# Padding every on-chip buffer of an attention and expert kernel to multiples of 128 bytes

## The edit

Two kinds of rest are placed. A helper, `in_lines`, takes the place of the plain placing of most buffers: behind each buffer whose size, rounded up to 32 bytes, is not a multiple of 128 bytes, it places an unused buffer for the difference. An unused buffer of 96 bytes is placed at the right end before the expert weights. Buffers of the routing's early context keep the plain placing. No instruction is added or removed.

```diff
+LINE = 128
...
         def keep(name, shape, dt=F32):
-            return top.enter_context(nc.sbuf_tensor(name, shape, dt))
+            return in_lines(top, nc, name, shape, dt)
...
         with ExitStack() as weights:
+            weights.enter_context(nc.sbuf_tensor("wexp_rest", [P, 24], F32, side="right"))
             d.wexp = weights.enter_context(nc.sbuf_tensor("wexp", [P, 2, 2, 2, d.KD * d.F1], F32R, side="right"))
...
+def in_lines(ctx, nc, name, shape, dt):
+
+    x = ctx.enter_context(nc.sbuf_tensor(name, shape, dt))
+    size = -(-mybir.dt.size(dt) * prod(shape[1:]) // 32) * 32
+    rest = -size % LINE
+    if rest:
+        ctx.enter_context(nc.sbuf_tensor(name + "_rest", [P, rest], mybir.dt.uint8))
+    return x
...
         def sb(name, shape, dt=F32):
-            return ctx.enter_context(nc.sbuf_tensor(name, shape, dt))
+            return in_lines(ctx, nc, name, shape, dt)
```

More of the change, by code:

```diff
@@ L17 @@
 from contextlib import ExitStack
+from math import prod
 import concourse.bass as bass
```

## The program it belongs to

```python
scores = scale * np.matmul(q, k.transpose(0, 1, 3, 2))
decay = cum[:, :, :, None] - cum[:, :, None, :]
scores = np.where(causal, -1000000000.0, scores + decay)
...
x = attention output, as (2304, 512)
for e in range(E):
    mask = expert_idx == e
    h = np.maximum(x[mask] @ w1[e], 0.0)            # 512 -> 1024
    out[mask] = gate_w[mask, None] * (h @ w2[e])    # 1024 -> 512
...
h = np.maximum(np.maximum(x @ w1, x @ w2), x @ w3)  # 512 -> 768
return (h @ w_out).astype(np.float32)               # 768 -> 512
```

## Baseline

| what | value |
|---|---|
| time, median of 3 runs | 879.99 us (879.72 to 880.33) |
| the profiled execution: time, span of its trace | 880.69 us, 878.9 us |
| TensorE matmuls (PE) busy | 861.0 us, 98% |
| TensorE weight loads (PEld) busy | 780.6 us, 89% |
| VectorE (DVE), ScalarE (ACT), GpSimd (POOL) busy | 418.2, 353.1, 268.9 us |
| granted TensorE clock, mean | 0.996 of full speed |
| L1465, experts, 512 columns: high rows into m_psH, m_psY | 401 and 402 ns each, x400 each |
| L1717, output up, 384 columns | 339 ns each, x288 |
| L1717, output down, 512 columns | 389 ns each, x108 |

### Its profile

One profiled execution on the slowest core, in us unless ns is written; L12 is line 12 of the kernel. 1 busy time (PEld: TensorE's weight loads), 2 busy tenths in 40 slices (PEclk: granted clock), 3 DMA queues, 4 the chain that ended last, 5 costly groups with the idle time before them and its releaser, 6 DMA issues.

```text
span 878.9 us, 16950 instructions
## 1 busy us (share of the span) xinstructions
PE 861.0 (98%) x5129; PEld 780.6 (89%) x5130; DVE 418.2 (48%) x925; ACT 353.1 (40%) x684; POOL 268.9 (31%) x277
## 2 busy tenths in 40 slices
PE   8999999999889999999999999999999999999998
PEld 7999999999768888888888888799999999999997
DVE  5777777778867644718974000145131312213121
ACT  4666666676745344334433443233211212121111
POOL 4433333544265554546554433301010100000000
PEclk8999999999999999999999999999999999999999
DMA  6556557874465634536664110333010100000001
GB/s 170 139 150 164 152 149 193 242 205 121 131 239 162 209 107 168 155 120 226 208 194 160 36 48 25 104 101 108 37 37 37 27 22 25 1 36 1 37 1 37
DMA packets 53272, 98.44 MB, mean 112 GB/s; under 512 B 23721, under 2 KB 27177, under 8 KB 53233
## 3 DMA queue, kind: packets, MB, share of 16 engines
q1 hardware_dynamic: 46336, 80.36, 31.0%
q0 software_dynamic: 3440, 11.27, 4.3%
q10 hardware_dynamic: 3456, 6.29, 1.9%
HBM read 79.67 MB, written 18.24 MB: 111 GB/s over the span
## 4 chain that ended last, share of the span: by engine, by line
PE 94%; DMA 2%; DVE 1%; ACT 1%; issue 1%; POOL 0%; SPq 0%; ACTq 0%; DVEq 0%
PE m_psY L1465 16%; PE m_psH L1465 15%; PE o_psU L1717 9%; PE o_psU L1719 9%; PE o_psU L1718 9%; PE psO L900 7%; PE psT L878 5%; PE psS L855 3%; PE o_psD L1719 3%; PE o_psD L1718 3%; PE o_psD L1717 3%; PE psS L856 2%; PE psO L895 2%; PE m_psT L1492 2%; PE psT L910 2%; DMA rows<-x_dram,token_at 1%
## 5 line engine op out<-in xcount | busy, mean ns | idle before, releaser
L1465 PE MATMUL m_psH<-wexp,m_x_high 128*128 x400 | 103.7, 401 | 1.1 <-ACT m_x_high L1401 1.0
L1360 POOL TENSOR_TENSOR m_h_low<-hT,m_h_high 128x512 fp32r<-128x512 f32 x48 | 78.7, 1662 | 76.2 <-ACT hT L1413 76.1
L1465 PE MATMUL m_psY<-wexp,m_h_high 128*128 x400 | 99.8, 402 | 0.9 <-ACT m_h_high L1412 0.9
L746 ACT ACTIVATE prob<-negs,rowmin 128x128 f32<-128x128 f32 (+2 forms) x144 | 83.4, 580 | 40.3 <-DVE rowmin L579 21.7
L1717 PE MATMUL o_psU<-x_high,wb_high 128*128 128x384 f32 x288 | 97.5, 339 | 0.0
L1719 PE MATMUL o_psU<-x_high,wb_low 128*128 128x384 f32 x288 | 96.3, 334 | 0.0
L1718 PE MATMUL o_psU<-x_low,wb_high 128*128 128x384 f32 x288 | 96.2, 334 | 0.0
L994 DVE TENSOR_TENSOR wexp<-raw,wexp 128x1024 fp32r<-128x1024 f32 x60 | 92.0, 1537 | 1.9
L1465 PEld LDWEIGHTS m_psY<-wexp,m_h_high 128*128 128x128 f32 x400 | 73.6, 189 | 17.4 <-issue 1.2
L1465 PEld LDWEIGHTS m_psH<-wexp,m_x_high 128*128 128x128 f32 x400 | 73.4, 188 | 17.2 <-issue 1.5
L1298 DVE CAST wexp<-raw 128x1024 fp32r<-128x1024 f32 x56 | 53.1, 949 | 67.4 <-PE m_psY L1465 65.8
(11 more groups left out here) (204 smaller groups left out, 1822.0 us busy)
## 6 DMA issues: line engine op xcount, KB each, us to landing
raw<-in_w SPq DMA_DIRECT2D x64, 512.0 KB, 4.8
qk_raw<-in_qk SPq DMA_DIRECT2D x64, 288.0 KB, 4.2
ys_dram<-y ACTq DMA_DIRECT2D x24, 256.0 KB, 2.0
vT_sb<-in_vT SPq DMA_DIRECT2D x16, 288.0 KB, 3.8
raw<-in_wf SPq DMA_DIRECT2D x6, 768.0 KB, 4.6
v_sb<-in_v SPq DMA_DIRECT2D x32, 128.0 KB, 2.6
out_rows_dram<-out_rows SPq DMA_DIRECT2D x16, 256.0 KB, 2.0
x_dram<-xall SPq DMA_DIRECT2D x3, 768.0 KB, 5.6
```

Of the source, the lines that this page charges most:

```text
L746: nc.scalar.activation(prob[b][:, 0:keys_of[b]], negs[b][:, :], ACT.Exp, bias=rowmin[b][:, :], scale=-1.0).then_inc(exp_done, 1)
L1360: nc.gpsimd.tensor_tensor(hl[:, half, :], hT[:, half, :], hh[:, half, :].bitcast(F32), ALU.subtract).then_inc(h_lo, 1)
L1465: return nc.tensor.matmul(out, rows[:, c, :], cols, start=start, stop=stop)
```

## On the chip

New time over old: 0.9927, so faster.

The kernel with the change takes 874.64 us (median of 18 runs, 872.52 to 879.49); the kernel before, run beside it, takes 880.85 us (18 runs, 879.72 to 884.19). The ratio is 0.9927, 95% interval [0.9916, 0.9939]: 0.7% faster, about 6.2 us.

What follows compares the result with a forecast made beforehand. The prediction took TensorE to bound the kernel and the change to alter only matmul spacing, whose extra it held independent of address: 880 - 0 = 879.9 us, range 856 to 881.5 us.

Steps and rivals of the forecast that it cites:

- TensorE bounds the kernel, and the other engines do not matter: Whole kernel: TensorE busy 861.0 of 878.9 us; some per cent gained or lost by other engines or transfers stays off the path.
- The extra is thus there at aligned addresses too, and I take it as a cost of such a matmul and its weight load, whatever the address. The sum is then 0 us: Expert and output stages: 21 and 13 ns a matmul beyond its columns taken as independent of address, so gain 0 us.
- one interval of 0.23 us between attention matmuls: Scores' matmul on aligned operands, 512 columns and 66 rows: next start after 0.23 us, 17 ns above its columns.
- 42 us if all extras came from the addresses: Expert and output stages: 1,200 x 21 ns + 1,296 x 13 ns would go if addresses caused all extras.
- the strongest way to the other side: Expert and output stages: extras mostly from reads beginning inside a 128-byte line; half of 42 us goes, about 859 us; "good chance".
- the rival: Expert and output matmuls: reads inside a 128-byte line cost most extras; half of 42 us goes; faster by over 0.2% given 0.31.
- the sum of 0: Whole kernel: matmul spacing unchanged by the moved addresses, gain 0 us, forecast 879.9 us.
- the likeliest case, no change: Whole kernel: time within 0.2% of before, chance 0.62.
- The chance of 0.31 for faster: Whole kernel: chance 0.31 that the change makes it faster by over 0.2%.

## Afterwards

### Why the prediction missed the gain

The main cause of the measured outcome: the 96 unused bytes put the experts' weights, the moving operand of 1,200 matmuls of 512 columns, at a multiple of 128 bytes, and each matmul then starts 4 to 5 ns sooner after the last, on average. A tile of 48 such matmuls went from 12.547 to 12.333 us with those 96 bytes alone (0.214 us, 4.5 ns each, 5.3 us over 25 tiles; ratio 0.9943 [0.9924, 0.9961]), and to 12.293 us with the whole change (0.254 us, 6.3 us over 25 tiles; 874.64 us beside 880.85). With all other buffers moved and the expert weights left where they were, the ratio was 0.9990 [0.9972, 1.0008]. With the expert weights moved by as little as 32 or 64 bytes, to a place that is still no multiple of 128, it was 0.9985 [0.9967, 1.0004] and 0.9997 [0.9982, 1.0012], so it is the multiple and not the move.

**TensorE bounds the kernel, and the other engines do not matter: held.** TensorE was busy for 861.0 us before and 857.9 us after. Nor does the spacing follow the load that VectorE and the transfers put on the memory. In the kernel before these two windows of the expert stage differ threefold in VectorE's work and twofold in the transfers' (columns: window, length, then busy us and instructions of PE, PEld, DVE, ACT, POOL, then clock, DMA share, GB/s):

```profile
350.00:450.00 100.00, 100.00 (x480) 81.74 (x479) 65.61 (x54) 39.55 (x72) 54.64 (x40) 1.00 0.53 174
450.00:550.00 100.00, 100.00 (x480) 81.72 (x479) 20.49 (x17) 39.56 (x72) 43.48 (x38) 1.00 0.25 83
```

and in the kernel after so do these:

```profile
350.00:450.00 100.00, 100.00 (x489) 83.25 (x488) 65.33 (x53) 39.88 (x73) 54.48 (x42) 1.00 0.55 174
450.00:550.00 100.00, 100.00 (x489) 83.24 (x488) 20.98 (x18) 40.20 (x73) 45.27 (x39) 1.00 0.26 84
```

480 and 480 instructions of TensorE before, 489 and 489 after, with VectorE at 65 or at 20 us and the transfers at 174 or at 83 GB/s. ScalarE does the same work in both windows, so they say nothing of it. In the kernel before, the last write into the expert weights begins at 461.9 us, and the tiles after it still take 12.547 us: the price was on TensorE's reads of them, not on anyone's writes.

**"The extra is thus there at aligned addresses too, and I take it as a cost of such a matmul and its weight load, whatever the address. The sum is then 0 us": this step failed.** The prediction had measured that an expert matmul takes 21 ns more than its 213 ns of columns, and had to split those 21 ns into a part that address sets and a part that it does not. It took the whole for fixed. Most of it is: in the stretch of twelve that the prediction read, 234 ns became 227.5 ns, still 14 ns above the columns. Over all 48 matmuls of a tile the mean gain is 5.3 ns (0.254 us / 48), a quarter of the 21. So the term was not 0 but 1,200 x 5.3 ns = 6.3 us.

The evidence for the step could not bear it. It was one interval of 0.23 us between attention matmuls, read to 10 ns, at 66 rows and followed by another kind of matmul; an effect of 5 ns is half of its rounding. It shows that a good part of the extra is there at a multiple of 128 too, not that all of it is. The same trace had a sharper hint: the same form, 512 columns, stood at 401 ns in the experts and at 389 ns in the output layer, and 12 matmuls in 2.81 us are 234 ns each where the output layer's take 227.5 (54 starts from 716.73 to 728.79 us). Those 6.5 ns over 1,200 matmuls are 8 us. They were the size of what the experts could gain, and they were there to be read; that an address would bring them, they did not show, as the output layer's operands stood at 64 and the experts' at 64 gained little (12.487 us a tile).

**42 us if all extras came from the addresses, of them half as the strongest way to the other side (859 us): the direction was right, the size was not.** The mechanism named there, reads that do not begin at a multiple of 128, agrees with the runs in the experts: with the moving operand at 32, 64 and 96 a tile takes 12.51, 12.49 and 12.55 us, with it at 0 it takes 12.33. The runs show that this start address counts, not how the memory is read inside. But the rival priced all of both stages. In the output layer both kinds of operand went from 64 to 0, and 200 us hold 1104 matmuls before and after: 1,296 matmuls at 13 ns, 17 of the 42 us, stayed where they were. So did 324 matmuls of 512 columns in the same stage that the sum left out. In the experts 5.3 of 21 ns went.

**The range, 856 to 881.5 us, held the time; the likeliest case, no change, did not come.** That 874.64 us lies inside is owed to the low end, which the rival set, and not to the sum of 0. The chance of 0.31 for faster was carried by the right mechanism and no forecast of a middle size: between all of the extras and none, the sum had no term.

On how matmuls follow each other: the Trainium skill, "TensorE: Matmul & The Clock Gate", section "Wait — 56ns, not 53.3ns?", has back-to-back matmuls of 512 columns 215.7 ns from start to start at the full clock, and "Back-to-back issue gap" says that in a stream of weight loads and matmuls both set the spacing, and gives about 131 ns for 512 columns. In this case's traces float32r matmuls of 512 columns, each with its own weight load, are 227.5 ns apart in the output layer and in the experts after the change: 12 ns above the first figure and far above the second, which does not show here. Whether the weight load has a part in these 12 ns, no run here shows.

### What to carry to other kernels

Where TensorE is busy without a gap, read the spacing of its starts over many equal tiles, and compare the same form of matmul between stages: 5 ns a matmul is invisible in busy time and in one pair of starts, and was 0.7% here. Place a float32r moving operand that is read over and over at a multiple of 128 bytes, which costs a few unused bytes (in the experts 64 was not enough), but expect a few ns of each matmul and not all that it takes beyond its columns. Do not count on it elsewhere before a trace shows it: the output layer of this kernel gained nothing from the same step from 64 to 0.

### What the runs showed of the hardware that was not expected

- The start address of the moving operand within 128 bytes changes how fast TensorE takes float32r matmuls. With the operand loaded as weights at 64, a tile with 48 of them took 12.333 us with the moving operand at 0, and 12.514, 12.487 and 12.547 us with it at 32, 64 and 96.
- The other buffers count as well, and less: with all of them moved, among them the operands loaded as weights from 64 to 0, a tile was shorter by 0.027 us with the expert weights at 96 and by 0.040 us with them at 0. TensorE waits for no other engine in this stretch, so the loaded operands are the likely part, but no run moved them alone.
- The effect depends on something besides the two addresses. With moving and loaded operands both at 64, the output layer's matmuls of 512 columns are 227.5 ns apart, as fast as at 0; with both at 64 the expert stage is 0.154 us a tile slower than with the moving operand at 0. The experts' operand is addressed through a register and the output layer's is not; whether that is the reason was not tried.
